# Weight loads, weight combinations, routing positions and the first gather moved in a fused attention and expert kernel

## What was changed

The edit has four parts.

- In stage 2, the load of weight set 4 of a turn is issued after the first two reciprocal rows, ahead of the last two (which wait for products of GpSimd). In the first turn, the load of set 5 moves behind the reciprocal rows.
- In stage 2, the positions of the block before (`places` on TensorE, `places` and `slots` on VectorE) move from weight set 6 to behind the block's last product, and TensorE's wait for `slots_done` from set 7 to the end of the turn.
- In stage 1, the sums, high copies and low remainders of a weight set are cut into 256-column pieces and spread over the pairs `c` = 2, 3 and the next 0; the store of the set moves from `c` = 0 to `c` = 1. In the last step, the preparation of block 0 of `x` is spread in another way over the pairs.
- The padding of expert 0's list is counted over one block fewer; the first gather waits for the rows of blocks up to 6 instead of up to 7 and is issued ahead of the last-but-one scatter of token numbers. Filler rows are written for the last two blocks instead of one.

```diff
...
@@ -516,18 +520,18 @@
                     sp.wait_ge(rec_done, b)
                     sp.sem_inc(rec_seen, 1)
                     store_rec(sp, m, b - 1)
-                if c == 0:
-                    sp.wait_ge(wc_lo, 2 * b + 2)
+                if c == 1:
+                    sp.wait_ge(wc_lo, NP * b + NP)
                     sp.dma_start(m["wsets"][ds(b, 1)].rearrange("a p (s n) -> p (a s) n", s=2), m["slots_f"][SLOT_OF[3]]
                                  ).then_inc(wc_out, 16)
                     if not at_end(b):
                         load_wraw(b + 1)
-                if at_end(b) and c == 0:
-                    sp.wait_ge(rec_out, 32)
-                    sp.wait_ge(lists, 32 + 16 * BQ)
-                    for k in range(DC):
-                        load_x0(k)
-                if at_end(b) and c >= 1:
+                if at_end(b):
+                    if c == 0:
+                        sp.wait_ge(rec_out, 32)
+                        sp.wait_ge(lists, 32 + 32 * BQ)
+                        for k in range(DC):
+                            load_x0(k)
                     if c == 1:
                         sp.wait_ge(wc_out, 16 * (FC - 1))
                         load_slot(sp, m, 0)
...
@@ -602,11 +606,10 @@
                 pool.wait_ge(x0_in[k // 2], 96)
                 pool.tensor_tensor(raw0[k], raw0[k], rec0[k], ALU.mult).then_inc(x0_norm, 1)
 
-            def weights_low(n, part):
-                at = slice(part * WR, min((part + 1) * WR, SLOT))
-                pool.wait_ge(wc_hi, 2 * n + part + 1)
-                pool.tensor_tensor(wset[:, 1, at], m["wsum" if part else "wraw"], wset[:, 0, at].bitcast(F32),
-                                   ALU.subtract).then_inc(wc_lo, 1)
+            def weights_low(n, k):
+                pool.wait_ge(wc_hi, NP * n + k + 1)
+                pool.tensor_tensor(wset[:, 1, k], wfrom[k], wset[:, 0, k].bitcast(F32), ALU.subtract
+                                   ).then_inc(wc_lo, 1)
 
             def step(b, c):
                 p, u = DC * b + c, c % 2
@@ -618,16 +621,23 @@
                 for g in range(NPG):
                     if more:
                         split_kq(pool, m, p + 1, 1 - u, g)
-                    if not at_end(b) and c >= 2 and g == 2:
-                        weights_low(b + 1, c - 2)
-                    if at_end(b) and (c, g) in ((0, 4), (1, 1), (1, 4), (2, 1)):
-                        x0_scaled(((0, 4), (1, 1), (1, 4), (2, 1)).index((c, g)))
-                    if at_end(b) and c == 2 and g == 4:
+                if c == 3 and not at_end(b):
+                    for k in range(3):
+                        weights_low(b + 1, k)
+                if c == 0 and (not isinstance(b, int) or b > 0):
+                    for k in range(3, NP):
+                        weights_low(b, k)
+                if at_end(b):
+                    if c < 2:
+                        x0_scaled(2 * c)
+                        x0_scaled(2 * c + 1)
+                    if c == 1:
                         pool.wait_ge(x0_norm, DC)
                         combine_t3(pool, m, x0)
-                if at_end(b) and c == 3:
-                    combine_t1_t2_t4(pool, m, x0, 0)
-                    for n in range(NP):
+                        combine_t1(pool, m, x0, 0)
+                    if c == 2:
+                        combine_t2_t4(pool, m, x0, 0)
+                    for n in {2: (B11, T1), 3: (T2, B21, B22, T3, T4)}.get(c, ()):
                         x_low(pool, m, x0, 0, n)
                 if not before(b, c, 1):
                     pool.wait_ge(w34_mm, FC)
...
@@ -709,12 +719,21 @@
                     act.wait_ge(m["comb"], (2, 3, 1, 4)[(T1, T2, T3, T4).index(n)])
                 x_high(act, m, x0, n)
 
-            def weights_high(n, part):
-                at = slice(part * WR, min((part + 1) * WR, SLOT))
-                act.wait_ge(wc_sum, 4 * n + 4)
-                if not (isinstance(n, int) and n == 0):
+            def weights_high(n, k):
+                act.wait_ge(wc_in, 16 * n + 16)
+                if k >= 3:
+                    act.wait_ge(wc_sum, 4 * n + (2, 1, 3, 4)[k - 3])
+                if k == 0 and not (isinstance(n, int) and n == 0):
                     act.wait_ge(wc_out, 16 * n)
-                act.copy(wset[:, 0, at], m["wsum" if part else "wraw"]).then_inc(wc_hi, 1)
+                act.copy(wset[:, 0, k], wfrom[k]).then_inc(wc_hi, 1)
+
+            def weights_high_at(b, c, place):
+                if not at_end(b) and c >= 2:
+                    for k in (((0,), (1,), (2,)), ((3,), (), (4,)))[c - 2][place]:
+                        weights_high(b + 1, k)
+                if c == 0 and (not isinstance(b, int) or b > 0):
+                    for k in ((5,), (), (6,))[place]:
+                        weights_high(b, k)
 
             def w3_high(j):
                 act.wait_ge(w3_in[j % 2], 16 * (j // 2 + 1))
...
@@ -745,26 +765,25 @@
                     kv_high(p - 1, not before(b, c, 2))
                     qexp(p - 1, 2, not before(b, c, 2))
                 kexp(b, c, 1)
+                weights_high_at(b, c, 0)
                 kexp(b, c, 2)
                 if before(b, c, 1):
                     take(act.copy, act, *before_this(b, c, 1), 0)
+                weights_high_at(b, c, 1)
                 kexp(b, c, 3)
                 if before(b, c, 1):
                     take(act.copy, act, *before_this(b, c, 1), 1)
                 else:
                     w34_high(FC - 1)
                 qexp(p, 0, not before(b, c, 1))
-                if not at_end(b) and c in (1, 2):
-                    weights_high(b + 1, c - 1)
-                if at_end(b) and c == 3:
-                    for n in (T1, T2, B21):
+                weights_high_at(b, c, 2)
+                if at_end(b):
+                    for n in {2: (B11,), 3: (T2, B21)}.get(c, ()):
                         x0_high(n)
                 kexp(b, c, 4)
                 qexp(p, 1, not before(b, c, 1))
-                if at_end(b) and c == 2:
-                    x0_high(B11)
-                if at_end(b) and c == 3:
-                    for n in (B22, T3, T4):
+                if at_end(b):
+                    for n in {2: (T1,), 3: (B22, T3, T4)}.get(c, ()):
                         x0_high(n)
 
             pairs(act, step)
@@ -792,15 +811,15 @@
                 dve.tensor_tensor(w34[:, 1, j], mm_ps[j % 2][:], w34[:, 0, j].bitcast(F32),
                                   ALU.subtract).then_inc(w34_lo, 1)
 
-            def weight_sums(n):
+            def weight_sum(n, k):
 
                 dve.wait_ge(wc_in, 16 * n + 16)
-                dve.tensor_tensor(wsum[:, 0], wraw[:, 3], wraw[:, 2], ALU.add).then_inc(wc_sum, 1)
-                dve.tensor_tensor(wraw[:, 3], wraw[:, 0], wraw[:, 3], ALU.subtract).then_inc(wc_sum, 1)
-                dve.wait_ge(wc_sum, 4 * n + 2)
-                dve.tensor_tensor(wsum[:, 1], wsum[:, 0], wraw[:, 0], ALU.subtract).then_inc(wc_sum, 1)
-                dve.wait_ge(wc_sum, 4 * n + 3)
-                dve.tensor_tensor(wsum[:, 2], wraw[:, 1], wsum[:, 1], ALU.subtract).then_inc(wc_sum, 1)
+                dve.wait_ge(wc_sum, 4 * n + k)
+                out, a, b, op = ((wsum[:, 0], wraw[:, 3], wraw[:, 2], ALU.add),
+                                 (wraw[:, 3], wraw[:, 0], wraw[:, 3], ALU.subtract),
+                                 (wsum[:, 1], wsum[:, 0], wraw[:, 0], ALU.subtract),
+                                 (wsum[:, 2], wraw[:, 1], wsum[:, 1], ALU.subtract))[k]
+                dve.tensor_tensor(out, a, b, op).then_inc(wc_sum, 1)
 
             w3_low(0)
             for h in range(WQ):
...
@@ -853,6 +873,9 @@
                     kv_low(p - 1)
                 maxima(b, c, 2)
                 shift(b, c, 2)
+                if c >= 2 and not at_end(b):
+                    weight_sum(b + 1, 2 * c - 4)
+                    weight_sum(b + 1, 2 * c - 3)
                 maxima(b, c, 3)
                 shift(b, c, 3)
                 if has1:
@@ -864,8 +887,6 @@
                 maxima(b, c, 4)
                 shift(b, c, 4)
                 q_low(dve, p, 0)
-                if c == 1 and not at_end(b):
-                    weight_sums(b + 1)
                 if has1:
                     take(dve.tensor_copy, dve, *before_this(b, c, 1), 2)
 
@@ -1199,15 +1220,17 @@
                     load_x(sp, m, i + 1)
                     if not has_before(i):
                         sp.wait_ge(m["num_done"], 4 * PAIRS)
-                        load_slot(sp, m, 5)
-                    for c in range(DC):
-                        if c >= 2:
-                            sp.wait_ge(x_norm, DC * i + DC + c - 1)
+                    load_rec(sp, m, i + 1, 0, rin[:, 0], r_in[0])
+                    load_rec(sp, m, i + 1, 1, rin[:, 1], r_in[1])
+                slot_after(i, 4, 0)
+                if more:
+                    for c in range(2, DC):
```

(82 more changed lines are left out.)

## What the kernel has to compute

```
attn = positive-feature linear attention: 8 batches x 8 heads, 576 rows, head size 64
    proj = q @ w_phi (and k @ w_phi); proj -= max|proj|; phi = [exp(proj), exp(-proj)]
    num = phi(q) @ (phi(k).T @ v);  den = phi(q) @ sum(phi(k)) + 1e-6;  x = num / den
x = attn laid out as 4608 tokens x 512
x = ((x @ w1) * (x @ w2)) @ w3 @ w_out                      # 512 -> 1024 -> 512
expert = argmax(x @ w_gate), 8 experts; gate = softmax probability of that expert
out = gate * (relu(x @ w1[expert]) @ w2[expert])           # 512 -> 1024 -> 512
```

## Baseline

| | before |
|---|---|
| median of 3 runs | 1600.05 us (1596.15 to 1600.31) |
| the profiled execution | 1583.62 us, span 1581.8 us |
| granted TensorE clock, mean | 0.971 |
| PE (matmuls) busy | 1465.0 us, 93% |
| PEld (weight loads) busy | 1324.3 us, 84% |
| DVE busy | 1110.5 us, 70% |
| ACT busy | 757.7 us, 48% |
| POOL busy | 678.2 us, 43% |
| 16 DMA engines, busy share of the queue with the loads | 55.6% |

### One profiled run, no edit

How to read it: one execution, slowest core, us unless ns; L and a number is a source line. 1 busy time by engine, 2 the same in 40 slices (tenths; PEclk the granted TensorE clock), 3 DMA queues, 4 the chain that set the end, 5 groups by cost and what they waited for, 6 DMA issues and landing times. The chain is left out here.

```text
span 1581.8 us, 34438 instructions
## 1 busy us (share of the span) xinstructions
PE 1465.0 (93%) x9250; PEld 1324.3 (84%) x9251; DVE 1110.5 (70%) x2243; ACT 757.7 (48%) x1762; POOL 678.2 (43%) x758
## 2 busy tenths in 40 slices
PE   9999989998796999999999989996799999999998
PEld 7898889888786998888898988895688878888887
DVE  4688888888672396867768686765387777777553
ACT  3577776777571323232231313222356666666551
POOL 2577767777582224253433335312233333323331
PEclk9999999999898999999999999998899999999999
DMA  6363455435757666666776667665457777776441
GB/s 213 117 187 106 136 152 163 123 109 159 225 184 255 218 208 163 223 186 221 206 223 205 167 222 191 217 187 139 115 181 235 236 232 228 239 228 206 140 149 69
DMA packets 134194, 291.04 MB, mean 184 GB/s; under 512 B 54416, under 2 KB 83856, under 8 KB 129922
## 3 DMA queue, kind: packets, MB, share of 16 engines
q1 hardware_dynamic: 126562, 270.27, 55.6%
q0 software_dynamic: 7584, 20.17, 4.0%
HBM read 226.42 MB, written 65.02 MB: 184 GB/s over the span
## 5 line engine op out<-in xcount | busy, mean ns | idle before, releaser
L186 PE MATMUL bank<-big,xs 128*128 (+1 forms) x2100 | 481.7, 390 | 3.3 <-DVE big L808 1.4
L186 PEld LDWEIGHTS bank<-big,xs 128*128 128x128 f32 x2100 | 393.9, 188 | 86.9 <-issue 3.9
L186 PE MATMUL bank<-xs,big 128*128 128x256 f32 x3024 | 388.1, 289 | 36.0 <-DMA big<-w_scratch 32.5
L186 PEld LDWEIGHTS bank<-xs,big 128*128 128x128 f32 x3024 | 382.4, 197 | 46.3 <-DMA big<-w_scratch 35.5
L186 PE MATMUL bank<-big 128*128 128x512 f32 (+1 forms) x1632 | 338.9, 352 | 20.4 <-POOL big L470 20.3
L186 PEld LDWEIGHTS bank<-big 128*128 128x128 f32 (+1 forms) x1632 | 254.5, 167 | 52.7 <-POOL big L470 21.6
L369 POOL TENSOR_TENSOR xs<-arena,xs 128x512 fp32r<-128x512 f32 x56 | 79.1, 1449 | 222.4 <-ACT xs L363 222.4
L908 PE MATMUL bank<-bigf 128*128 128x66 f32 (+1 forms) x1152 | 150.8, 272 | 12.5 <-ACT bigf L684 7.9
L310 ACT COPY evict<-bank 128x256 f32<-128x256 f32 x72 | 27.1, 376 | 275.9 <-PE bank L186 275.9
L908 PEld LDWEIGHTS bank<-bigf 128*128 128x128 f32 x1152 | 144.9, 194 | 16.4 <-ACT bigf L684 9.7
L684 ACT ACTIVATE bigf<-arena 128x256 f32<-128x256 f32 (+1 forms) x320 | 110.1, 400 | 53.4 <-DVE arena L834 46.0
(11 more groups left out here) (225 smaller groups left out, 1887.6 us busy)
## 6 DMA issues: line engine op xcount, KB each, us to landing
big<-w_scratch SPq DMA_DIRECT2D x56, 1792.0 KB, 8.1
arena<-we SPq DMA_DIRECT2D x32, 1024.0 KB, 5.9
arena<-h_scratch SPq DMA_DIRECT2D x148, 128.0 KB
kqraw<-kq SPq DMA_DIRECT2D x32, 576.0 KB, 3.9
h_scratch<-xsf SPq DMA_DIRECT2D x36, 512.0 KB
w_scratch<-big SPq DMA_DIRECT2D x8, 1792.0 KB, 7.2
rows_scratch<-arena SPq DMA_DIRECT2D x36, 256.5 KB, 5.5
xT_scratch<-arena SPq DMA_DIRECT2D x32, 288.0 KB
```

What stands on the lines that cost most here:

```text
L186: ins = nc.tensor.matmul(out, left[a], right[b], start=first and n == 0, stop=last and n == 2, **more)
```

## Measured

The edit saved 3.2% of the run time.

| | before | after |
|---|---|---|
| median | 1598.1 us (1595.1 to 1600.31) | 1544.82 us (1543.74 to 1551.44) |
| ratio after to before | | 0.9676, 95% interval 0.9643 to 0.971 |
| the profiled execution, span | 1583.62 us, 1581.8 us | 1551.44 us, 1549.7 us |
| granted TensorE clock, mean | 0.971 | 0.982 |
| PE (matmuls) busy | 1465.0 us, 93% | 1477.4 us, 95% |

The kernel became 53 us faster. The two traces differ by 32 us only: the profiled execution of before was 14.5 us faster than its median, that of after, the slowest of its four, 6.6 us slower than its median.

The account below looks back on a forecast made before the run. The prediction took TensorE, busy 93% of the span, to bound the kernel, with the change acting on its waits. Its terms, 36 + 12 + 18 + 4 = 70 us, gave 1530 us, between 1500 and 1566 us.

Parts of the forecast that it names:

- the gather one block ahead: Stage 2's end: the 16.9 us wait for the first gather goes behind products, a few us return at the second; 12 us.
- the earlier load of weight set 4: Stage 2 turns: set 4 loads some 10 us earlier, ahead of late reciprocal rows; 48 us at stake, 36 us taken.
- 16 us of clock lost behind them: Stage 2: products behind longer waits for weight sets run slower; six losses of 2.7 us make 16 us.
- the first block's 11.5 us: Stage 2, first turn: its 11.5 us may partly come back as a wait for set 5.
- the row of 5.20 us: Stage 2: 42 products took 7.92 us behind a 3.82 us wait, the same 42 two sets later 5.20 us.
- the positions, 4 us: Stage 2: the positions' wait is 5.9 us; a wait for slots may appear at each turn's end; 4 us gained.
- the feared wait for slots: Stage 2, end of each turn: a wait for the slots may appear; in the slower case 5 us in eight turns.
- Stage 1, 18 us: Stage 1: small pieces and earlier sums remove most of TensorE's 20.3 us and ScalarE's 25.8 us waits; 18 us gained.
- The strongest way to a slower kernel: Stage 2: slot waits cost 5 us in eight turns plus clock; late reciprocal rows and set 5 cancel set 4's gain; 1610 us.

## Looking back

### Why the prediction was right in direction and too large in size

The forecast was 1530 us, between 1500 and 1566 us, as a sum of 70 us in four terms. Measured were 1544.82 us, 53 us less than before. The mechanisms named were there; a cost was missing, and one term was too large. The sizes below are judged by the traces, which show 32.1 us; the other 21 us of the timed difference belong to no stage that a trace shows. 32 us off the 1600 us of before would have been 1568 us, so that the time fell inside the range owes something to luck.

**The main cause of the gain** is that waits of a TensorE that was busy 93% of the time went away in four places. By the traces, stage 1 ended 16.7 us earlier, the first block of stage 2 took 14.0 us less, the next seven 13.0 us less and the last, with the first gather, 17.5 us less. Of these 61.2 us, 6.3 us were given back at the second and third gathers and 22.8 us in the tile loop.

**The missing term: two more tiles, +22.6 us.** The prediction took the gather one block ahead as a matter of waits, 12 us. That was right as far as it went: 17.5 us gained, and 6.3 us returned where the second gather stands behind a scatter, 11.2 us in all. But the list of expert 0 must then be padded from the count of seven blocks, 128 tokens instead of 576, so 256 filler places are computed, two tiles of 128 tokens. With the kernel before padded by the same 256 places and nothing else changed, the ratio was 1.0142 (1.0 to 1.9% slower), 22.6 us; with the changed kernel's padding set to zero, its tile loop fell by 20.8 us. With this term the forecast would have been near 1553 us. It could have been read ahead: the diff counts one block fewer, and the inputs give the counts. By these numbers the earlier gather cost about twice what it gained.

**The over-sized term: the earlier load of weight set 4, 36 us.** The forecast counted 32.5 us of waits for weight sets and 16 us of clock lost behind them, and held back 12 us because the first block's 11.5 us might return. The waits did go, from 32.5 us to 4.1 us. The step that failed is that they would come out of the time. With the order of loads alone changed, the kernel gained 6.5 us (ratio 0.9959, 0.9942 to 0.9975). It was the first block that paid in full, 73.6 us instead of 85.1 us; blocks 1 to 7 took 485.2 us instead of 482.0 us, no gain. There TensorE's waits were 27.1 us before, 21.0 us of them for weight sets, and 26.8 us with the loads early, all on VectorE, and the granted clock stayed at 0.97, so the clock lost behind the waits did not return either. That loss was also sized too large: the products behind the seven waits for weight sets took 5.30 to 7.95 us against 5.20 us at full clock, 12.8 us together and not 16 us (and the row of 5.20 us that the forecast compared with stands one weight set later, not two).

While TensorE waited for a weight set, VectorE caught up; without that wait VectorE itself is the limit. It has 28 of a block's 32 logits within four weight sets, and a logit that meets GpSimd's preparation of the next block takes 1.77 us instead of 0.69 us. This load is not new: the logits of blocks 1 to 7 took 181.5 us of VectorE before the change and 179.7 us after it. With half of each logit's columns left out, the same blocks of the changed kernel took 443.3 us instead of 469.0 us at full granted clock, and the waits on VectorE fell from 15.1 us to 1.3 us. That is the evidence for VectorE as the next limit. How much of it is the collision and how much the number of logits stays open: holding GpSimd's four combinations back behind the logits brought nothing (a span of 1550.6 us beside 1549.7 us), as they then met another chain of VectorE. In the changed kernel itself, the three blocks with 27.7 to 28.7 us of logits took 68.4 to 69.2 us, and the four with 22.3 to 25.5 us took 64.9 to 66.3 us; that suggests about 3 us for the collision in a block that has it, but it is no test.

The collision agrees with the Trainium skill, page "SBUF — State Buffer", section "Who interferes with whom": a VectorE instruction with two SBUF inputs contends with a GpSimd instruction that reads SBUF. The trace agrees: the logit has two SBUF inputs and is stretched from 0.69 to 1.77 us; a sum that reads PSUM beside SBUF kept its 0.41 us during GpSimd's work.

**The term that stays open: the positions, 4 us.** Their wait of 5.9 us is gone, and the feared wait for slots at the end of each block did not show. What the move is worth no run shows alone. With the positions left in place, that wait was 5.6 us in blocks 1 to 7 before, 10.4 us with the load order alone changed and 10.0 us with the stage 1 pieces alone, and those blocks took 482.0, 485.2 and 483.4 us; with all parts they took 469.0 us. So the 13.0 us gained there came only with the positions moved, by themselves or together with the early loads. Loads and positions were forecast at 40 us; blocks 0 to 7 gained 27.0 us.

**Stage 1, 18 us.** Right in size: alone, the 256-column pieces gave 24.1 us (ratio 0.9848, 0.981 to 0.9886), 16 us of them seen in the trace as the earlier end of stage 1. But less came from where the prediction looked first: the wait for GpSimd's remainders only fell from 20.3 us to 15.5 us. ScalarE's 25.8 us wait for weight sums is gone, and so is TensorE's wait of 7.9 us for the exponents of `k`; that the second follows from the first is argued from the order of ScalarE's work, not tested. TensorE's wait for the exponents of `q` rose from 7.9 us to 9.5 us.

**The strongest way to a slower kernel**, late reciprocal rows and a late set 5, did not happen: after the first block's 1.33 us wait for set 4, no further set was waited for in that block.

### What to carry to other kernels

Before a wait is counted as gain, look at which engine used it to catch up: an engine that is late only within a part of a loop is hidden by a wait there, and becomes the limit when the wait goes. Work that is started on partial data needs padding for what is not yet known; count, from the inputs, how much work the padding adds before counting the wait it removes. Where two edits act on waits in the same loop, as the loads and the positions here, measure each alone and both together; here one of the two was never measured alone.

### What the runs showed of the hardware

VectorE and GpSimd, both reading two operands from SBUF, advanced in step: a logit of 512 columns rose from 0.69 to 1.77 us, and GpSimd's combination from about 1.29 to 1.62 us. Even tiny VectorE instructions pay: three sums of 8 columns took 2.64 us beside GpSimd and 0.57 us without it. Behind waits of 2.54 us and 0.58 us, with 6 products between them, TensorE's next 36 products took 7.17 us at a granted clock of 0.61; 36 took 4.58 us behind a wait of 0.68 us, at 1.00. In the first block, 42 products took 5.29 us behind a wait of 1.33 us in the kernel after, and 6.69 us behind one of 2.31 us in the kernel with the load order alone changed.
